# Gate logits by routing group, with the gate weights held in column groups, in a fused attention and mixture-of-experts kernel

## The edit

The products for the logits are turned around: the gate and noise weights (16 columns) are the stationary side, in one 32-column group of the array for each tile of a routing group, and `xT` moves through. The logits thus come out as 16 rows by 128 tokens for each tile; VectorE copies them to `lgT`, TensorE turns them back, and VectorE reads them into `lg`. This is done once for each routing group and not once for each tile. `xT` has four buffers in place of two, and turning a tile of x waits for the copy of the tile before, and no longer for its logits. On TensorE the ranks of the second group stand ahead of the turn of tile 9's second half of probabilities, and on VectorE its reads and positions stand ahead of the maxima of tile 10. GpSimd's wait for the values of tile 9 ahead of the scatters of tiles 5 and 6 is gone.

```diff
+GROUP_STARTS = tuple(at for at, to in GROUP_OF)
+GATE_ROWS = 32
...
-        xT = att.tensor("xT", [P, 2, KD, P], F32)
+        xT = att.tensor("xT", [P, GMAX, KD, P], F32)
+        lgT = att.tensor("lgT", [P, P], F32)
...
             scatter(4, 1)
-            pool.wait_ge(pv_done, 10)
             scatter(5, 0)
...
             def x_to_logits(t):
                 act.wait_ge(x_turned, t + 1)
-                if t >= 2:
-                    act.wait_ge(logits_done, t - 1)
+                if t >= GMAX:
+                    act.wait_ge(logits_done, 2 * group_of(t - GMAX) + 1)
...
             def noise_exp(g):
-                act.wait_ge(lg_ready, to)
+                act.wait_ge(lg_ready, 2 * g + 2)
...
-            def read_logits(t):
-                dve.wait_ge(logits_done, t + 1)
-                dve.tensor_copy(lg[:, t, :], ps[:, 7, 0:2 * E]).then_inc(lg_ready, 1)
+            def move_logits(g):
+                n = GROUP_OF[g][1] - GROUP_OF[g][0]
+                dve.wait_ge(logits_done, 2 * g + 1)
+                dve.tensor_copy(lgT[0:n * GATE_ROWS, :], ps[0:n * GATE_ROWS, 7, 0:P]).then_inc(lg_ready, 1)
+
+            def read_logits(g):
+                at, to = GROUP_OF[g]
+                dve.wait_ge(logits_done, 2 * g + 2)
+                turned_back = ps[:, 7, P:P + (to - at) * GATE_ROWS].rearrange("p (t e) -> p t e", e=GATE_ROWS)
+                dve.tensor_copy(lg[:, at:to, :], turned_back[:, :, 0:2 * E]).then_inc(lg_ready, 1)
...
             x_rows(3)
             even_probs(4)
             maxima(6)
-            read_logits(3)
+            even_probs(5)
+            move_logits(0)
             denominators(4)
             x_rows(4)
-            even_probs(5)
+            maxima(7)
+            read_logits(0)
             route_a(0)
-            maxima(7)
...
             even_probs(7)
-            read_logits(6)
+            move_logits(1)
+            read_logits(1)
             route_a(1)
...
             route_chosen(1)
-            read_logits(7)
-            maxima(10)
             read_ranks(1)
             early_count()
             places(1)
+            maxima(10)
...
             x_split(head, 0, xa_lo, xa_hi, 0, P, 4)
             x_split(head, 1, xa_lo, xa_hi, 1, P, 5)
+            move_logits(3)
             read_ranks(2)
-            read_logits(11)
+            read_logits(3)
...
             def turn_x(s):
                 pe.wait_ge(x_ready, s + 1)
                 if s >= 1:
-                    pe.wait_ge(lg_ready, s)
+                    pe.wait_ge(xT_ready, s)
+                if s in GROUP_STARTS and s > 0:
+                    pe.wait_ge(lg_ready, 2 * group_of(s))
...
-            def logits(t):
+            def logits(g):
...
-                pe.wait_ge(xT_ready, t + 1)
+                pe.wait_ge(xT_ready, to)
                 for k in range(KD):
-                    mm = pe.matmul(ps[:, 7, 0:2 * E], xT[:, t % 2, k, :], wg[:, k, :], start=(k == 0), stop=(k == KD - 1))
+                    for t in range(at, to):
+                        rows = slice((t - at) * GATE_ROWS, (t - at) * GATE_ROWS + 2 * E)
+                        mm = pe.matmul(ps[rows, 7, 0:P], wg[:, k, :], xT[:, t % GMAX, k, :], start=(k == 0), stop=(k == KD - 1),
+                                       skip_group_check=True)
                 mm.then_inc(logits_done, 1)
+
+            def turn_logits(g):
+                n = (GROUP_OF[g][1] - GROUP_OF[g][0]) * GATE_ROWS
+                pe.wait_ge(lg_ready, 2 * g + 1)
+                pe.transpose(ps[:, 7, P:P + n], lgT[0:n, :], ident[0:n, 0:n]).then_inc(logits_done, 1)
...
             turn_probs(5, 0)
             turn_probs(5, 1)
-            logits(3)
+            logits(0)
             values(4)
             scores(7)
+            turn_logits(0)
             values(5)
...
             turn_probs(7, 1)
-            logits(6)
+            logits(1)
+            turn_logits(1)
             turn_probs(8, 0, fill=4)
...
             values(8)
-            logits(7)
-            turn_probs(9, 1)
             pe.wait_ge(xT_ready, 8)
-            pe.wait_ge(lg_ready, 8)
             ranks(1)
             early_counts()
+            turn_probs(9, 1)
             scores(11)
...
             turn_first(3)
-            logits(11)
+            logits(3)
             ranks(2)
+            turn_logits(3)
             pe.wait_ge(head.xlo_ready, 2)
             up_early(0)
```

More of the change, by code:

```diff
@@ L118, in turns_before, with group_of @@
     return sum(len(row_tiles(HEADS[i])) for i in range(p))
+def group_of(t):
+    return sum(t >= at for at in GROUP_STARTS) - 1
 def loads_of(p, t):
@@ L814, in x_to_logits @@
                 act.wait_ge(x_turned, t + 1)
-                if t >= 2:
-                    act.wait_ge(logits_done, t - 1)
-                act.activation(xT[:, t % 2, :, :], ps[:, 7, :].rearrange("p (k n) -> p k n", n=P), ACT.Copy).then_inc(xT_ready, 1)
+                if t >= GMAX:
+                    act.wait_ge(logits_done, 2 * group_of(t - GMAX) + 1)
+                act.activation(xT[:, t % GMAX, :, :], ps[:, 7, :].rearrange("p (k n) -> p k n", n=P), ACT.Copy).then_inc(xT_ready, 1)
             def noise_exp(g):
                 at, to = GROUP_OF[g]
-                act.wait_ge(lg_ready, to)
+                act.wait_ge(lg_ready, 2 * g + 2)
                 act.activation(rt[:, R_U, 0:to - at, :], lg[:, at:to, E:2 * E], ACT.Exp).then_inc(u_ready, 1)
@@ L1182, in route_noise @@
                 n = to - at
-                dve.wait_ge(lg_ready, to)
+                dve.wait_ge(lg_ready, 2 * g + 2)
                 dve.wait_ge(ln_ready, g + 1)
@@ L1257, in _ @@
             x_rows(1)
-            read_logits(0)
             summary(1, 0)
@@ L1264, in _ @@
             x_rows(2)
-            read_logits(1)
             summary(1, 2)
@@ L1269, in _ @@
             key_sums(6)
-            read_logits(2)
             key_sums(7)
@@ L1290, in _ @@
             mean_rows(1, 1)
-            read_logits(4)
             even_probs(6)
@@ L1294, in _ @@
             x_rows(6)
-            read_logits(5)
             maxima(9)
@@ L1317, in _ @@
             even_probs(10)
-            read_logits(8)
             denominators(10)
@@ L1321, in _ @@
             split_first(1)
-            read_logits(9)
             x_rows(10)
+            move_logits(2)
             denominators(11)
             even_probs(11)
+            read_logits(2)
             route_a(2)
@@ L1329, in _ @@
             route_noise(2)
-            read_logits(10)
             route_top(2)
@@ L1725, in turn_x @@
                 mm.then_inc(x_turned, 1)
-            def logits(t):
-                if t == 0:
+            def logits(g):
+                at, to = GROUP_OF[g]
+                if g == 0:
                     pe.wait_ge(g_in, 16)
-                pe.wait_ge(xT_ready, t + 1)
+                pe.wait_ge(xT_ready, to)
                 for k in range(KD):
-                    mm = pe.matmul(ps[:, 7, 0:2 * E], xT[:, t % 2, k, :], wg[:, k, :], start=(k == 0), stop=(k == KD - 1))
+                    for t in range(at, to):
+                        rows = slice((t - at) * GATE_ROWS, (t - at) * GATE_ROWS + 2 * E)
+                        mm = pe.matmul(ps[rows, 7, 0:P], wg[:, k, :], xT[:, t % GMAX, k, :], start=(k == 0), stop=(k == KD - 1),
+                                       skip_group_check=True)
                 mm.then_inc(logits_done, 1)
+            def turn_logits(g):
+                n = (GROUP_OF[g][1] - GROUP_OF[g][0]) * GATE_ROWS
+                pe.wait_ge(lg_ready, 2 * g + 1)
+                pe.transpose(ps[:, 7, P:P + n], lgT[0:n, :], ident[0:n, 0:n]).then_inc(logits_done, 1)
             def early_counts():
@@ L1768, in last_ranks @@
             def last_ranks():
-                pe.wait_ge(lg_ready, NT)
+                pe.wait_ge(lg_ready, 8)
                 ranks(3)
@@ L1912, in _ @@
             turn_probs(2, 1)
-            logits(0)
             scores(5)
@@ L1917, in _ @@
             turn_probs(3, 0)
-            logits(1)
             turn_probs(3, 1)
@@ L1923, in _ @@
             turn_probs(4, 1)
-            logits(2)
             scores(6)
@@ L1938, in _ @@
             pe.wait_ge(xT_ready, 5)
-            pe.wait_ge(lg_ready, 4)
             ranks(0)
@@ L1942, in _ @@
             pe.wait_ge(rank_read, 1)
-            logits(4)
             turn_probs(6, 0)
@@ L1948, in _ @@
             values(6)
-            logits(5)
             turn_probs(7, 0)
@@ L1973, in _ @@
             turn_probs(10, 1)
-            logits(8)
             turn_x(9)
             values(10)
-            logits(9)
+            logits(2)
             turn_probs(11, 0)
+            turn_logits(2)
             warm_up(2, 1)
@@ L1983, in _ @@
             values(11)
-            logits(10)
             warm_up(5, 3)
```

## What the kernel has to compute

```python
# 1. block-local attention plus block summaries: B=2, H=8, S=768, head_dim=64
k_sum = max of k over blocks of 32;  v_sum = mean of v over blocks of 32
scores = [scale*q@k.T where |i-j| < 16, else -1e9 | scale*q@k_sum.T + log(32)]
a = softmax(scores);  x = a @ concat(v, v_sum)          # -> x [1536, 512]
# 2. top-2 of 8 experts, F=1024
noisy = x @ w_gate + log1p(exp(x @ w_noise)) * noise
top2, weights = two largest of noisy, softmax over the two
for e in experts:
    out[rows of e] += weight * (relu(x[rows of e] @ w1[e]) @ w2[e])
# 3. dense layer, d_ff=2048
h = relu(out @ w_in);  y = (s*h*h + b) @ w_out
```

## The kernel as it stood

| | |
|---|---|
| time, median of 3 | 675.43 us (673.86 to 681.82) |
| profiled execution | 676.18 us, span 674.5 us |
| TensorE busy | 657.4 us (97%) |
| VectorE / ScalarE / GpSimd busy | 272.1 / 209.6 / 308.6 us |
| 60 to 80 us: TensorE, VectorE, ScalarE, GpSimd busy of 20 us | 18.24, 13.32, 16.07, 12.37 us |
| 80 to 100 us: the same | 18.30, 16.00, 13.63, 6.51 us |
| 140 to 220 us: TensorE busy of 80 us | 80.00 us |

### One profiled run, no edit

One profiled execution on the slowest core, in us unless ns is written; L12 is line 12 of the kernel. 1 busy time (PEld: TensorE's weight loads), 2 busy tenths in 40 slices (PEclk: granted clock), 3 DMA queues, 4 the chain that ended last, 5 costly groups with the idle time before them and its releaser, 6 DMA issues.

```text
span 674.5 us, 10280 instructions
## 1 busy us (share of the span) xinstructions
PE 657.4 (97%) x3949; PEld 549.1 (81%) x3949; DVE 272.1 (40%) x607; ACT 209.6 (31%) x488; POOL 308.6 (46%) x278
## 2 busy tenths in 40 slices
PE   7999999999999799999999999999999999999998
PEld 3575779788888798989898988888888888888886
DVE  6677687311215517112212266672324235052230
ACT  2766873312212112121212123232233213241131
POOL 1546535979579983889898516001040020200000
PEclk9999899999999899999999999999999999999999
DMA  9998224999979893948997989802030020100001
GB/s 250 279 284 285 111 100 180 339 346 339 404 283 357 304 329 110 389 175 300 329 331 258 334 336 325 280 0 63 1 124 1 0 63 1 63 1 0 1 0 63
DMA packets 54312, 130.48 MB, mean 193 GB/s; under 512 B 6918, under 2 KB 10246, under 8 KB 54262
## 3 DMA queue, kind: packets, MB, share of 16 engines
q0 software_dynamic: 29616, 82.62, 35.0%
q1 hardware_dynamic: 24646, 47.18, 21.5%
HBM read 104.10 MB, written 24.89 MB: 191 GB/s over the span
## 4 chain that ended last, share of the span: by engine, by line
PE 90%; DVE 4%; DMA 3%; issue 1%; ACT 1%; POOL 0%; SPq 0%; ACTq 0%
PE ps L407 25%; PE ps L408 25%; PE ps L409 25%; PE ps L1639 2%; DMA xb<-x_sorted 2%; PE ps L1781 2%; PE ps L1667 2%; PE ps L1715 2%; PE ps L1690 2%; DVE gap L1411 1%; PE ps L1653 1%; PE ps L1634 1%; PE ps L1732 1%; PE ps L1806 1%; PE ps L1807 1%
## 5 line engine op out<-in xcount | busy, mean ns | idle before, releaser
L593 POOL TENSOR_TENSOR w_lo<-w_raw,w_hi 128x1024 fp32r<-128x1024 f32 x48 | 115.2, 2454 | 18.6 <-DMA w_hi<-in_w_pieces_dram 17.7
L1561 DVE SCALAR_TENSOR_TENSOR sqr<-relu,sbb 128x512 f32<-128x512 f32 x48 | 36.1, 753 | 113.0 <-ACT relu L977 112.3
L407 PE MATMUL ps<-x_hi,w_hi 128*128 128x448 f32 (+6 forms) x224 | 77.8, 348 | 3.7 <-DVE h_lo L1117 3.7
L802 ACT ACTIVATE h_hi<-ps 128x448 fp32r<-128x448 f32 (+6 forms) x56 | 28.3, 505 | 167.0 <-PE ps L409 167.0
L408 PE MATMUL ps<-x_lo,w_hi 128*128 128x448 f32 (+6 forms) x224 | 77.4, 346 | 0.0
L409 PE MATMUL ps<-x_hi,w_lo 128*128 128x448 f32 (+6 forms) x224 | 77.3, 345 | 0.0
L408 PE MATMUL ps<-y_lo,w_hi 128*128 128x512 f32 (+1 forms) x200 | 76.1, 381 | 0.0
L407 PE MATMUL ps<-y_hi,w_hi 128*128 128x512 f32 (+1 forms) x200 | 76.1, 381 | 0.0
L409 PE MATMUL ps<-y_hi,w_lo 128*128 128x512 f32 (+1 forms) x200 | 76.1, 381 | 0.0
L407 PE MATMUL ps<-w_hi,g_hi 128*128 128x512 f32 x192 | 75.5, 393 | 0.0
L409 PE MATMUL ps<-w_hi,g_lo 128*128 128x512 f32 x192 | 74.8, 390 | 0.0
(11 more groups left out here) (263 smaller groups left out, 1211.4 us busy)
## 6 DMA issues: line engine op xcount, KB each, us to landing
w_raw<-in_w_pieces_dram POOLq DMA_DIRECT2D x56, 512.0 KB, 13.3
w_hi<-in_w_pieces_dram POOLq DMA_DIRECT2D x56, 512.0 KB, 14.1
xb<-x_sorted SPq DMA_DIRECT2D x22, 256.0 KB, 6.7
y_sorted<-ysb SPq DMA_DIRECT2D x22, 256.0 KB, 2.1
x_sorted<-zrow SPq DMA_DIRECT2D x6, 896.0 KB, 12.2
w_raw<-in_w_pieces_dram SPq DMA_DIRECT2D x8, 512.0 KB, 6.9
w_hi<-in_w_in_dram POOLq DMA_DIRECT2D x8, 512.0 KB, 7.5
w_raw<-in_w_in_dram SPq DMA_DIRECT2D x8, 512.0 KB, 8.2
```

The source lines that it names most:

```text
L407: pe.matmul(acc, l_hi, r_hi, start=start, stop=False, skip_group_check=True)
L593: pool.tensor_tensor(piece(w_lo, slot, k), piece(w_raw, slot, k), piece(w_hi, slot, k).bitcast(F32), ALU.subtract).then_inc(pieces_split, 1)
L802: act.activation(hi[:, i // FT % 2, i % FT, 0:rows], ps[:, i % FT, 0:rows], ACT.Relu).then_inc(sg.hhi_ready, 1)
L1561: dve.scalar_tensor_tensor(out=sqr[:, :], in0=relu[:, i % 2, :], scalar=sbb[:, 0:1], in1=relu[:, i % 2, :], op0=ALU.mult, op1=ALU.mult).th ...
```

## Measured

The edit cost 1.3% of the run time.

The changed kernel takes 681.5 us (median of 6 runs, 679.36 to 687.12) against 673.82 us (6 runs): ratio 1.0134, 95% interval 1.0091 to 1.0178. It is 1.3% slower, about 8 to 9 us, where 3.6 us less was forecast. The profiled execution took 684.06 us, span 682.4 us; the mean granted TensorE clock of the whole span was 0.982 of full speed, against 0.995 before.

What follows compares the result with a forecast made beforehand. The prediction took the time to follow the first expert product's start, which waits for rows: landing 4.4 us earlier, less 0.4 us for the last copy and some 0.4 us for attention's tail, 675.4 - 3.6 = 671.8 us, 80% range 668.5 to 675.5.

Steps and rivals of the forecast that it cites:

- the credit for the column groups: Logits on TensorE before the expert products: 7 us of TensorE time goes, 1 us credited by the second group's time.
- A second sentence: Group 0 on TensorE: the new turn back stands behind tile 7's scores and maxima, so its ranks come no sooner.
- The rival named: Groups 1 and 2: extra hops delay ScalarE's noise chain, ranks and exponentials slip 2 us more than scatters win; 677 us.
- The ranks and scatters: Second group's ranks go about 2.3 us sooner; the gap before the third scatter shrinks from 1.46 to 0.30, another 1.2 us.
- The forecast's term for that tail: End of the attention, before the first expert product: some 0.4 us lost because the attention's own tail must keep up.
- 3.2 us for positions: Second routing group: positions come 3.2 us earlier, from ranks about 2.3 us sooner and the 1 us credited.
- The last group's copy: Before the first expert product: TensorE waits 0.4 us for this copy, queued on VectorE behind both row splits.

## Afterwards

### Why the prediction was wrong

**The main cause.** TensorE's clock. In the changed kernel TensorE stands still twice between 47 and 56 us, 3.55 us in the middle of the scores of tile 7 and 0.79 us ahead of the scores of tile 8. From about 51.5 us its clock is 1.2 and not 2.4 GHz, for 20.5 us. The expert products start 10.3 us later (108.02 against 97.73 us), and the run is 1.34% longer. With the logits in column groups and the ranks and scatters left as they were, the kernel took 681.8 us, ratio 1.0122, so this part carries the whole loss. With six products of zeros added ahead of the second gap, and nothing else changed, the low stretch was 3.4 us and the time 676.5 us, ratio 1.0063; with the noise exponential (ScalarE's first step on the gathered logits) one place later in ScalarE's order, 6.8 us and 678.3 us, ratio 1.0046.

The spans of all eight profiled executions go with the time at half clock (without the last 10 us of each). "Lighter transfers" means that the zero fill and two weight pieces were sent later:

| kernel | us at half clock | span, us |
|---|---|---|
| before, ranks and scatters sooner | 3.4 | 670.9 |
| changed, six products of zeros added | 6.8 | 673.3 |
| before, lighter transfers | 6.9 | 673.5 |
| before | 6.8 | 674.5 |
| changed, noise exponential later | 13.7 | 677.4 |
| changed, ranks and scatters as before | 23.8 | 680.2 |
| changed, lighter transfers | 23.9 | 680.4 |
| changed | 23.9 | 682.4 |

At half clock 17.1 us more can cost up to 8.6 us of work, an estimate; the spans of the changed kernel and the one before differ by 7.9 us. The table is of one execution each, but the others say the same: over its six executions the changed kernel has a mean clock of 0.983, the one before 0.996, and 0.013 of 674 us is 8.8 us.

**How it adds up in the trace.** The first group of means starts 5.3 us late (58.07 against 52.78 us): 3.55 us of stall and the waits and half-clock products behind it, less 1.9 us by which TensorE had been ahead at the scores of tile 7 (46.92 against 48.80 us). From the means to the ranks of group 0 another 3.9 us go (66.38 against 57.19 us in all), nearly all in means at half speed: 3.64 + 3.77 against 1.92 + 2.03 us, 3.5 us more. From there the lag grows to 11.0 us (87.74 against 76.78 us at the turn of tile 9's second half of probabilities); the ranks of the second group, which were moved ahead of that turn, lag 8.7 us, and the first expert product 10.3 us. By the end 7.9 us are left in the two spans; the kernel before shows a clock of 0.96 in 200 to 240 us where the changed one has 1.00.

**The step that failed** is the credit for the column groups: the forecast said that 7 us of TensorE time goes and that only the size of the gain is open, and put it at 1 us. The products went nearly as said: 12.2 us of logits instructions became 4.2, and four short turns of 1.3 us together were added. But this part by itself made the kernel 8.2 us slower (by the ratio 1.0122). The forecast priced products and waits, all at the clock of the kernel before, and gave the clock no term, nor the exponentials that stand behind the gathered logits. That the removed products had kept the clock up by filling time is a reading; what was tried is products of zeros in one place. The Trainium skill says in "TensorE: Matmul & The Clock Gate", section "Part 1: The HAM clock gate", that an idle TensorE falls to half rate and that sustained work frees it again. The traces agree with the first: the clock of the changed kernel is at 1.00 through the 3.55 us stall and at 0.50 from about 51.5 until 72 us, with a wait and the means next. They agree with the second as well: in the kernel before with lighter transfers, where other products followed a stall of 1.79 us without a wait, the clock was back at 1.00 by about 53 us. But from 56 to 64 us the changed kernel's TensorE counts as busy all the time and stays at 0.50, so the busy time of the profile does not show when the clock comes back.

**A second sentence was half right.** The forecast saw that the turn back stands behind the scores and maxima of tile 7 and took from it that the ranks of group 0 come no sooner. It took the delay of the group to cost nothing else, and did not follow ScalarE's order. The noise exponential waited 6.42 us for the logits, and tile 6's exponentials, which need no logits, stood behind it. With that order put right in one line, TensorE no longer waited ahead of the scores of tile 8, while a stall of 3.00 us was still there. Two kernels with lighter transfers show it as well: stalls of 1.79 and 2.15 us ending within 0.3 us of each other gave a low stretch of 3.4 us in the old order of logits and of 20.5 us in the grouped one.

**The rival named** (the extra hops of the second and third group delay the noise chain on ScalarE, 677 us) had the right queue, but the wrong group and the wrong price: it was the first group that held up the exponentials, and the rival counted 2 us of slip and again no clock.

**The ranks and scatters were right in kind and too large in the sum.** Alone they gave about 1.8 us (672.42 us against 674.61 of the kernel before on the same chip, ratio 0.9973, interval 0.9954 to 0.9992) where 2.3 + 1.2 us stood. The first scatter started 2.1 us sooner, the gap ahead of the third fell from 1.46 to 0.30 us, and the first expert product came 2.2 us sooner. Part of that is luck of the forecast: up to 1.0 us of the 1.8 goes with a clock that was low for less time, an estimate: mean clocks of 0.9974 and 0.9959 over the executions, their difference times 674 us. In this trace, and in that of both parts together, the product is not held up by rows at all: ahead of it stand the attention's last products and the splits on VectorE, so sooner rows could bring nothing more. The forecast's term for that tail was 0.4 us. (Its 3.2 us for positions should be 3.3, the sum of 2.3 and 1; nothing hangs on it.)

**The last group's copy** was priced at 0.4 us and is 0.38 us in the trace: the turn back at 107.82 us waits that long for VectorE.

**The stop in the scores of tile 7** was first taken for the change's doing, and it is only in part. TensorE stops after the same matmul, the 586th or 587th on record, in all eight traces: for about 0.3 us in the kernel before, 0.8 us in it with ranks and scatters sooner, 1.79 us in it with lighter transfers, and 1.62 to 3.55 us in the five kernels with grouped logits. Each time one packet of 16 KB on a queue for instructions lands 1.35 to 1.60 us before TensorE goes on, so what it waits for is most likely instructions. In the changed kernel that packet landed at 49.71 us, in the one before at 48.27 us. The 3.55 us are thus of two parts: TensorE, whose logits products are shorter now, got to the place 1.9 us sooner, and it could go on 1.7 us later (51.31 against 49.63 us).

**What stays open.** What sets the moment at which the packet comes is not shown: putting off the zero fill and two weight pieces left a stop of 2.15 us. The kernel with the noise exponential moved keeps 0.46% and the one with work added 0.63%, and most of that is again the clock. Their mean clocks over ten executions each are 0.9920 and 0.9938, against 0.9963 in the kernel before beside them; the differences times 674 us are 2.9 and 1.7 us, an estimate, and the added products are 1.3 us more at full clock. The one execution with the exponential moved that ran at a clock of 1.000 took 671.64 us, the four of the kernel before 670.2 to 671.1 us. How much each of the two idle times does to the clock by itself was not tried.

### What to carry to other kernels

Before taking small products out of an interleaved stage, look at what TensorE would do in their place: if it would wait, its clock may fall and the dense work behind it takes up to twice as long (here 3.64 against 1.92 us for the first means). When results are gathered into groups, follow every in-order queue that reads them: an instruction that now waits for the whole group holds up all that stands behind it, so move it back behind work that does not need the group. And test a suspected clock loss by adding products of zeros in the gap: if the time falls with more work, and the trace shows the low stretch shrink, it was the clock.

### What was not expected of the hardware

TensorE ran dry in the middle of 32 like products, with no semaphore in sight, up to 3.55 us long. In the changed kernel 587 matmuls stand ahead of that place and 462 ahead of a smaller stop of 0.43 us at 41.55 us; the kernel before has its stop of 1.39 us at 40.38 us behind 463:

```profile
0.00:41.60 41.60, 37.63 (x462) 21.11 (x462) 30.01 (x78) 23.64 (x107) 16.67 (x20) 1.00 1.00 262
0.00:47.80 47.80, 43.41 (x587) 25.63 (x587) 32.54 (x83) 27.09 (x120) 18.93 (x22) 1.00 1.01 261
```

```profile
0.00:40.40 40.40, 36.54 (x463) 21.98 (x463) 28.48 (x76) 21.67 (x97) 16.69 (x20) 1.00 1.00 263
```

So the stops are tied to places in the instruction stream, 125 matmuls with 125 weight loads apart, whatever the time. The packets of 16 KB on the queue for instructions fit: in the changed kernel they landed at 40.64 and 49.71 us, and TensorE went on at 41.99 and 51.31 us; in the kernel before at 40.38 and 48.27 us, and it went on at 41.77 and 49.63 us. That points to the supply of instructions. The Trainium skill, "Runtime: NRT & Kernel Launch", section "Instruction fetch mechanics", has instructions come in blocks of 16 KiB, 256 instructions, over a DMA queue of the engine's own, and calls the cost of a boundary "mostly hidden". The spacing of about 250 agrees; the stop of 3.55 us does not agree with the second half.
